# First expert inside the loop, token-list scatters in the last stage, edge loads of v in two parts, last output tiles one by one

### What does this kernel compute?

```python
# attention, per batch (2) and head (8), seq 576, head_dim 64
q_d, k_d, v_d = mean of q, k, v over groups of 4 positions
x = repeat(softmax(q_d k_d^T / 8) v_d, 4) + softmax(masked(|i-j| < 4, q k^T / 8)) v
# mixture: one expert per token
logits = x @ w_gate                       # 512 x 8
e, gate = argmax(logits), softmax(logits)[e]
# the first 288 tokens of each expert are kept, the others give 0
y = gate * (relu(x @ w1[e]) @ w2[e])      # w1: 512 x 1024, w2: 1024 x 512
# feed-forward
h = y @ w_in                              # 512 x 2048
out = (h * tanh(log1p(exp(min(h, 20))))) @ w_out   # softplus is h above 20
```

### What does the change do?

1. The four windows of v with 67 rows are loaded as 64 rows and 3 rows.
2. Expert 0 goes into the loop on ScalarE, VectorE and TensorE. The waits that held only for it are gone or hold for all experts, and the zeroing of x2L now counts in `s_yc`.
3. The nine scatters of the token list move behind the expert stage, between GpSimd's subtractions of the first sweep; that sweep is written out on GpSimd.
4. The first matmuls of the last stage wait for x2L chunk by chunk.
5. In the last step, `gL` is made in three parts of 128 tokens, each output tile has its own three matmuls, copy and scatter, and the middle copy goes to VectorE.

```diff
-                sp.dma_start(vwin[lo - r0:hi - r0, g, :].rearrange("p (h d) -> p h d", h=H),
-                             v[b, :, lo:hi, :].rearrange("h s d -> s h d")).then_inc(s_vw[b], 16)
+                for a, z in [(lo, hi)] if hi - lo == WIN else [(lo, lo + BLK), (lo + BLK, hi)]:
+                    sp.dma_start(vwin[a - r0:z - r0, g, :].rearrange("p (h d) -> p h d", h=H),
+                                 v[b, :, a:z, :].rearrange("h s d -> s h d")).then_inc(s_vw[b], 16)
@@ gpsimd
-            pool.wait_ge(s_slot, 1)
-            for t in range(NT):
-                pool.wait_ge(s_h, M1 * min(t, E - 1) + M1 // 2 + t // E)
+            def list_tokens(t):
+
                 pool.indirect_dma_start(tok_dram, bass.IndirectOffsetOnAxis(ap=slot[:, t:t + 1], axis=0),
                                         toku[:, t:t + 1], None).then_inc(s_tsc, 16)
...
-                    pool.wait_ge(s_ob, SWEEP * sweep + t + 1)
+                    if sweep < SWEEP - 1:
+                        pool.wait_ge(s_ob, SWEEP * sweep + t + 1)
+                    else:
+                        pool.wait_ge(s_lob[t], 1)
...
-            for sweep in range(SWEEP):
+            pool.wait_ge(s_slot, 1)
+            for i in range(MF):
+                lows(0, i // 4, i % 4)
+                if i < NT:
+                    list_tokens(i)
+            for sweep in range(1, SWEEP):
@@ scalar
-                    if first:
-                        act.wait_ge(s_yz, 2)
...
             act.wait_ge(s_tab, 1)
-            expert(0, True, False)
-            with act.Fori(1, E - 1) as e:
-                expert(e, False, False)
-            expert(E - 1, False, True)
+            act.wait_ge(s_yz, 1)
+            with act.Fori(0, E - 1) as e:
+                expert(e, False)
+            expert(E - 1, True)
...
-            out_copy(SWEEP - 1)
+            act.wait_ge(s_out, 16 * SWEEP * (SWEEP - 1))
+            for t in (0, 2):
+                act.wait_ge(s_lt, t + 1)
+                copy(ob[:, t, :], ps[:, out_bank(SWEEP - 1, t), :]).then_inc(s_lob[t], 1)
@@ vector
-            V.tensor_copy(x2L[:, :, :], nothing).then_inc(s_yz, 1)
+            V.tensor_copy(x2L[:, :, :], nothing).then_inc(s_yc, M2)
...
-            expert(0)
-            with dve.Fori(1, E) as e:
+            with dve.Fori(0, E) as e:
                 expert(e)
...
+                    if static and i - 2 == SWEEP * MF - 1:
+                        for t in range(SWEEP):
+                            toks_ = slice(t * P, (t + 1) * P)
+                            dve.wait_ge(s_gh, i - 1)
+                            low(gL[:, r2 % 2, toks_], ps[:, 3 + r2, toks_], gH[:, r2 % 2, toks_], s_lgl)
...
+            dve.wait_ge(s_out, 16 * SWEEP * (SWEEP - 1))
+            dve.wait_ge(s_lt, 2)
+            V.tensor_copy(ob[:, 1, :], ps[:, out_bank(SWEEP - 1, 1), :]).then_inc(s_lob[1], 1)
@@ tensor
                         if m == 0:
-                            pe.wait_ge(s_xe, K1 * e + (c + 1 if first else K1))
-                        elif first and c == 0 and m < 4:
-                            pe.wait_ge(s_xe, K1 * e + m + 1)
+                            pe.wait_ge(s_xe, K1 * e + c + 1)
...
-                if not first:
-                    pe.wait_ge(s_yc, e * M2)
+                pe.wait_ge(s_yc, (e + 1) * M2)
...
-            expert(0, True, False)
-            with pe.Fori(1, E - 1) as e:
-                expert(e, False, False)
-            expert(E - 1, False, True)
+            with pe.Fori(0, E - 1) as e:
+                expert(e, False)
+            expert(E - 1, True)
...
                 for c in range(K1):
+                    if static and i == 0:
+                        pe.wait_ge(s_yc, M2 * E + c + 1)
...
                 for t in range(SWEEP):
+                    if final:
+                        pe.wait_ge(s_lgl, t + 1)
...
+                    if final:
+                        last.then_inc(s_lt, 1)
+                if not final:
+                    last.then_inc(s_l2, 1)
...
-            pe.wait_ge(s_yc, M2 * E)
```

More of the change, by code:

```diff
@@ L233, in build @@
         s_e, s_out = sem("mish_residual"), sem("out_stored")
+        s_lgl = sem("last_g_low")
+        s_lt = sem("last_tiles_done")
+        s_lob = [sem(f"last_tile_copied{t}") for t in range(SWEEP)]
         block = ctx.enter_context(nc.Block())
@@ L546, in _ @@
                 wi_low(r, r)
-            for sweep in range(SWEEP):
+            pool.wait_ge(s_slot, 1)
[4 more added lines that the diff above has]
+            for sweep in range(1, SWEEP):
                 for r in range(4):
                     lows(sweep, 0, r)
-                if sweep:
-                    scatter_out(sweep - 1)
+                scatter_out(sweep - 1)
                 hi = MF // 4 if sweep < SWEEP - 1 else MF // 4 - 1
@@ L645, in _, with expert @@
                 xe_copy(0, c)
-            def expert(e, first, last):
+            def expert(e, last):
                 off = act.value_load(off_i[0:1, bass.ds(e, 1)], min_val=0, max_val=N)
@@ L958, in mish @@
                 if third:
-                    dve.wait_ge(s_gh, i - 1)
-                    low(gL[:, r2 % 2, :], ps[:, 3 + r2, 0:SW], gH[:, r2 % 2, :], s_gl)
+                    if static and i - 2 == SWEEP * MF - 1:
[3 more added lines that the diff above has]
+                            low(gL[:, r2 % 2, toks_], ps[:, 3 + r2, toks_], gH[:, r2 % 2, toks_], s_lgl)
+                    else:
+                        dve.wait_ge(s_gh, i - 1)
+                        low(gL[:, r2 % 2, :], ps[:, 3 + r2, 0:SW], gH[:, r2 % 2, :], s_gl)
                 if second:
@@ L1096, in attend @@
                     if t == 0:
-                        pe.wait_ge(s_vw[0], 16 * BPB)
+                        pe.wait_ge(s_vw[0], 16 * (BPB + 2))
                     if t == NT // 2:
-                        pe.wait_ge(s_vw[1], 16 * BPB)
+                        pe.wait_ge(s_vw[1], 16 * (BPB + 2))
                     if t in (0, NT // 2):
@@ L1230, in body, with hidden @@
                         pe.sem_inc(s_xt3, 1)
-                    hidden(e, first, w)
-                    result(e, first, last, w)
+                    hidden(e, w)
+                    result(e, last, w)
                 by_width(pe, tokens_of(pe, e), body)
-            def hidden(e, first, w):
+            def hidden(e, w):
                 for m in range(M1):
@@ L1242, in hidden, with result @@
                         if m == 0:
-                            pe.wait_ge(s_xe, K1 * e + (c + 1 if first else K1))
-                        elif first and c == 0 and m < 4:
-                            pe.wait_ge(s_xe, K1 * e + m + 1)
+                            pe.wait_ge(s_xe, K1 * e + c + 1)
                         last = mm(ps[:, m % 4, 0:w], w1_tile(c, m), xe[:, c, 0:w], c == 0, c == K1 - 1)
                     last.then_inc(s_h, 1)
-            def result(e, first, last_, w):
-                if not first:
-                    pe.wait_ge(s_yc, e * M2)
+            def result(e, last_, w):
+                pe.wait_ge(s_yc, (e + 1) * M2)
                 for c in range(M1):
@@ L1298, in ff_step, with emit2 @@
                 emit2(out_sweep, tile, rr, static and i % MF == 0, static and i % MF == MF - 1)
-            def emit2(sweep, tile, rr, first, last_):
+            def emit2(sweep, tile, rr, first, last_, final=False):
                 hi_, lo_ = woH[:, bass.ds(tile, 1), :], woL[:, bass.ds(tile, 1), :]
@@ L1310, in emit2 @@
                     last = mm(o, gL[:, rr % 2, toks_], hi_, False, last_)
-                last.then_inc(s_l2, 1)
-            pe.wait_ge(s_yc, M2 * E)
+                    if final:
+                        last.then_inc(s_lt, 1)
+                if not final:
+                    last.then_inc(s_l2, 1)
             pe.wait_ge(s_wol, E)
@@ L1321, in _ @@
             for i in range(SWEEP * MF - LAG, SWEEP * MF):
-                pe.wait_ge(s_gl, i + 1)
-                emit2(SWEEP - 1, i % MF, i % 4, False, i == SWEEP * MF - 1)
+                final = i == SWEEP * MF - 1
+                if not final:
+                    pe.wait_ge(s_gl, i + 1)
+                emit2(SWEEP - 1, i % MF, i % 4, False, final, final)
 _INS = ["q", "k", "v", "moe_w_gate", "moe_w1", "moe_w2", "moe2_w_in", "moe2_w_out"]
```

### What did one profiled run look like?

How to read it: one execution, slowest core, us unless ns; L and a number is a source line. 1 busy time by engine, 2 the same in 40 slices (tenths; PEclk the granted TensorE clock), 3 DMA queues, 4 the chain that set the end, 5 groups by cost and what they waited for, 6 DMA issues and landing times.

```text
span 519.2 us, 10098 instructions
## 1 busy us (share of the span) xinstructions
PE 461.8 (89%) x3622; PEld 428.7 (83%) x3623; DVE 287.6 (55%) x675; ACT 213.2 (41%) x462; POOL 128.0 (25%) x121
## 2 busy tenths in 40 slices
PE   7685999888857879959999979999999999999993
PEld 7675888777847879959999978999999999999982
DVE  2757699688210101101010128998888888888881
ACT  2223443451311313313222326665666655756541
POOL 8333412512000000000000133333335222253202
PEclk9978899898996989979999999999999999999998
DMA  9954548932665769958878751231214122141001
GB/s 194 181 104 96 115 89 313 355 141 77 211 166 184 229 189 294 288 184 269 273 263 246 209 103 63 81 80 42 82 41 143 43 78 63 60 139 43 0 1 61
DMA packets 71795, 75.17 MB, mean 145 GB/s; under 512 B 32712, under 2 KB 47432, under 8 KB 71752
## 3 DMA queue, kind: packets, MB, share of 16 engines
q1 hardware_dynamic: 70024, 69.85, 47.9%
q0 software_dynamic: 1728, 4.72, 2.4%
HBM read 65.12 MB, written 9.44 MB: 144 GB/s over the span
## 4 chain that ended last, share of the span: by engine, by line
PE 69%; DMA 9%; DVE 6%; SPq 6%; issue 6%; ACT 2%; POOL 0%; POOLq 0%; ACTq 0%; DVEq 0%
PE ps L995 66%; DMA x_by_expert<-x_sb 5%; SPq L364 4%; SPq L348 2%; DMA qk_tok<-in_k 2%; DMA raw<-in_moe_w_in 2%; PE ps L1212 1%; DMA xg<-x_by_expert 1%; DMA x_by_expert<-x_sb,xslot 1%; PE ps L1008 0%; DVE mx L789 0%; DVE pr L793 0%; DVE gL L919 0%; PE ps L1068 0%; DVE sm L799 0%
## 5 line engine op out<-in xcount | busy, mean ns | idle before, releaser
L995 PE MATMUL ps<-xe,raw 128*128 128x128 f32 (+2 forms) x512 | 77.2, 317 | 21.0 <-issue 20.8
L995 PEld LDWEIGHTS ps<-xe,raw 128*128 128x128 f32 x512 | 75.7, 208 | 22.2 <-issue 22.1
L523 POOL TENSOR_TENSOR wiL<-raw,wiH 128x512 fp32r<-128x512 f32 x48 | 61.9, 1291 | 123.8 <-DVE mg L972 111.4
L995 PE MATMUL ps<-hid,raw 128*128 128x128 f32 (+2 forms) x512 | 70.8, 297 | 0.0
L919 DVE TENSOR_TENSOR woL<-wo_in,woH 128x1024 f32 (+1 forms) x8 | 9.8, 1226 | 109.6 <-ACT woH L565 109.6
L995 PEld LDWEIGHTS ps<-hid,raw 128*128 128x128 f32 x512 | 69.0, 191 | 0.0
L995 PE MATMUL ps<-x2H,wiH 128*128 128x384 f32 x192 | 64.9, 338 | 2.7 <-DVE x2L L919 2.7
L995 PE MATMUL ps<-x2H,wiL 128*128 128x384 f32 x192 | 64.6, 336 | 0.0
L995 PE MATMUL ps<-x2L,wiH 128*128 128x384 f32 x192 | 64.4, 336 | 0.0
L995 PE MATMUL ps<-woH,gH 128*128 (+1 forms) x144 | 56.8, 394 | 2.2 <-DVE gL L919 2.2
L995 PE MATMUL ps<-woL,gH 128*128 (+1 forms) x144 | 56.6, 393 | 0.0
(11 more groups left out here) (127 smaller groups left out, 757.5 us busy)
## 6 DMA issues: line engine op xcount, KB each, us to landing
raw<-in_moe_w SPq DMA_DIRECT2D x32, 1024.0 KB, 7.6
raw<-in_moe_w_in SPq DMA_DIRECT2D x24, 512.0 KB, 3.6
x_by_expert<-x_sb SPq DMA_DIRECT2D x1, 4608.0 KB, 23.8
xg<-x_by_expert SPq DMA_DIRECT2D x8, 512.0 KB, 3.6
wo_in<-in_moe_w_out SPq DMA_DIRECT2D x8, 512.0 KB, 7.1
v<-in_v SPq DMA_DIRECT2D x4, 576.0 KB
qk_tok<-in_q SPq DMA_DIRECT2D x8, 256.0 KB, 5.6
qk_tok<-in_k SPq DMA_DIRECT2D x8, 256.0 KB, 5.0
```

What stands on the lines that cost most here:

```text
L523: nc.gpsimd.tensor_tensor(wiL[:, r, :, :], raw_wi_tile(r), wiH[:, r, :, :].bitcast(F32), ALU.subtract).then_inc(s_wil, 1)
L995: return T.matmul(out_, a, b, start=start, stop=stop, skip_group_check=True)
```

### How fast was the old version?

| | |
|---|---|
| median of 3 runs | 523.13 us (518.1 to 523.88) |
| profiled execution: time, span | 521.05 us, 519.2 us |
| PE busy | 461.8 us, 89% of the span |
| DVE, ACT, POOL busy | 55%, 41%, 25% of the span |
| granted TensorE clock, mean | 0.957 of full speed |
| chain that ended last | PE 69%, DMA 9%, DVE 6%, SyncE's queue 6%, issue 6%, ACT 2% |
| attention and routing | 0 to 133.9 us |
| experts | 133.9 to 308.6 us |
| last stage | 308.6 to 519.2 us |
| instruction loads (q8) | 30 packets, 0.49 MB |
| PE idle ahead of the last stage's first matmul | 2.7 us, ended by DVE's x2L |
| one matmul of that stage (384 columns) | 336 to 338 ns |

### What happened to the run time?

New time over old: 0.9658, so faster.

| | before | after |
|---|---|---|
| median | 521.5 us (518.1 to 523.88, 4 runs) | 503.6 us (500.42 to 506.04, 4 runs) |
| profiled execution: time, span | 521.05, 519.2 us | 505.88, 504.1 us |
| first matmul of expert 0 | 133.94 us | 130.06 us |
| first matmul of expert 0 to first of the last stage | 174.7 us | 163.8 us |
| from there to the end of the span | 210.6 us | 210.2 us |

The change makes the kernel faster: ratio 0.9658, 95% interval 0.9565 to 0.9751. The median falls by 17.9 us; the forecast was 11, with 505 to 519 us as its range. The kernel before varies between 512 and 525 us from execution to execution, and the ratios in this document count only the lower part of its runs, so medians of all runs are given beside them.

The account below looks back on a forecast made before the run. TensorE is busy for 89% of the span, so the change pays only where it idles. Terms of 5, 3.5, 1 and 1.5 us sum to 11 us: 523.1 - 11 = 512 us, range 505 to 519.

Parts of the forecast that it names:

- the term named first: Loads of v ahead of the experts: with 64+3 rows TensorE's 5.3 us wait for q and k goes, 5 us saved.
- the token list: Token-list scatters moved out of the expert stage: they leave a busy DMA stretch for one with room, 0 us.
- the loop: Expert loop: with expert 0 inside, the 9.31 us gap before expert 1 shrinks to the size of the other two, 3.5 us.
- the start of the last stage: Last stage starts on the first chunk of x2L, three 0.34 us matmuls of slack: 1 us saved.
- The 13.38 us issue: Load of v ahead of the expert buffer's zero fill: releases that fill, but VectorE's router chain ends later, so 0 us.
- a body of another width: Expert loop: TensorE's idle times before experts 1, 2 and 4 read as instruction fetches when the width changes; 9.31, 5.27, 5.94 us.
- the last tiles: End of the kernel: output scatters released singly start about 1.5 us earlier, 1.5 us saved.
- The opposite case: Each loop-body entry fetches anew, expert 0 pays 9.3 us, only 2.5 us saved: 530 us; chance of slower 0.04.

### Why was the prediction right in direction and wrong in size?

The forecast was 512 us, 11 us less than before, with a range from 505 to 519 us; measured were 503.6 us. (Of these 8.4 us, 1.6 lie in the starting value: the forecast took 523.1 us for the kernel before, of which a fourth run made 521.5.) The direction was right and so was the term named first; it and the token list were set too low, the loop and the start of the last stage too high.

**The main cause.** The 67-row loads of v hold up everything behind them in SyncE's queue. Split into 64 + 3 rows and nothing else changed, the kernel took 512.2 us where the kernel before, measured together with it, took 520.9: 8.7 us. Put back into the changed kernel as 67 rows, they raised it from 503.6 to 510.6 us: 7.0 us. That is some 40 to 50% of the 17.9 us, the largest single share. The trace of before shows the mechanism: the DMA rate lies flat at 18 GB/s around each of these loads, against 150 to 250 beside it; one later load of v took 13.38 us to issue, and a tile of q and k came 5.3 us late for TensorE. With the split all three are gone.

The flat rate is that of one DMA engine: between 45 and 46 us of the changed kernel with the 67-row loads put back, the rate was 18 GB/s and the mean busy share of the 16 engines 0.08, where one of 16 would be 0.06. The Trainium skill, in "DMA: Bandwidth & Descriptors", section "Why a DMA increments its semaphore by 16 and not by 1", says that a transfer runs on the largest number up to 16 that divides the slowest dimension of both sides. By that rule 67 rows, a prime, get one engine, 64 rows 16 and 70 rows 14. The traces agree for the 67 rows, by the share of 0.08; for 64 and 70 they show only that no such stretch is left, not how many engines ran.

**The first term was mis-sized.** I took the 5.3 us wait as the price of the 67-row loads and forecast 5 us. The first matmul of expert 0 came at 133.8 to 137.1 us in six traces with these loads (mean 135.1) and at 126.4 to 130.1 us in five without (mean 128.0): 7.1 us. Beyond the wait itself the matmuls of that stretch run slower: between 30 and 60 us TensorE was busy for 21.6 to 24.8 us at a granted clock of 0.77 to 0.89 of full speed in the six, and for 26.4 to 28.2 us at 0.89 to 1.00 in the five.

**The 13.38 us issue was given nothing.** The zero fill behind it is issued 14.9 us earlier in the changed kernel (56.87 against 71.73 us). In the kernel before it had landed by 95.5 us, and the chain on VectorE that sets the last x scatter ran until 125 us, so nothing in the traces speaks against giving it nothing; it was not tried by itself.

**The step that failed is the token list.** I wrote that it "leaves a busy DMA stretch for one with room: 0". Moved alone, it took the kernel from 521.2 to 513.5 us; put back into the changed kernel, it raised it from 503.6 to 507.8 us. So it is worth 4 to 8 us, the upper figure loosely measured, and with the loads of v 2 to 4 us above the forecast it is why the time lies below the range. The traces show two places where moving nine scatters of under 1 us each on GpSimd, off the critical path, saved TensorE time.

First, its idle time before expert 1, an instruction fetch, was shorter with the list out of the expert stage: 7.9 and 8.1 us against 9.3 to 10.7 with expert 0 ahead of the loop and all four bodies, 4.6 to 4.8 against 6.1 and 6.2 with expert 0 in it. Before expert 2 it was 3.4 and 5.0 against 5.3 to 5.4, and 3.4 to 3.7 against 3.8 and 4.1. How the list does this is open. It is not that a scatter is under way beside the fetch: in the kernel before, the packets of the first two scatters move between 142 and 144 and between 170 and 172 us, and the scatters have landed by 146 and 174 us, while the gaps lie at 149.3 to 158.7 and 179.9 to 185.2 us.

Second, the load of w_in for the last stage comes late: ScalarE waited 5.9 to 6.8 us for it in all six traces with the list in the expert stage, and 1.3 us in all five with the list moved; in three of the six TensorE then waited 3.3 to 4.0 us for the parts made from it, against 1.9 to 2.2 us in the five. Here two list scatters are under way beside the load. They took 4.7 to 8.2 us to land, where all nine land in 2.0 to 2.7 us once moved, and with the list put back into the changed kernel the second load of w_in, issued 2.8 us behind the last of them, took 9.06 us to land, where it takes 3.6 us in the changed kernel. The DMA engines were not busy meanwhile: between 286 and 288 us of that trace they moved 5 GB/s.

With expert 0 in the loop, the time from the first matmul of expert 0 to the last stage was 168.5 and 168.9 us with the list in it, and 163.7 to 164.0 us in the three traces with the list moved: 5 us. Why so small a scatter (128 entries of 4 bytes) holds other transfers up was not isolated. Both experiments with the list also changed whether GpSimd's first sweep is a loop or written out, which was not tried by itself, so a part of the 4 to 8 us can belong to that.

**The loop was over-valued, for a wrong reason.** I read the idle times before experts 1, 2 and 4 as the fetch of a body of another width, and gave 3.5 us to expert 0 in the loop. That they are fetches is borne out: of the ten instruction packets of 16 KB that the kernel before fetches on queue q8 between 134 and 275 us, nine lie in or within 1 us of the three gaps. (A packet doesn't always mean a gap: with the split loads alone three were fetched between 236 and 254 us while TensorE ran on.) Code size matters too: with the never-used body for width 288 removed, the packets between 200 and 275 us fell from 3 to 0, and the kernel from 520.9 to 513.6 us. That this time came out of the later gaps is not shown, since two traces with all four bodies had none before experts 3 to 7 either. That they go by width is wrong: experts of another width followed without a gap, and an expert of the same width with one. And the gap before expert 4 is no property of the kernel: a second execution of it had none there and 3.3 us before expert 6. The loop shortens the gaps before experts 1 and 2, from 7.9 and 5.0 to 4.6 and 3.4 us, and all five traces with expert 0 in the loop have 3.1 to 3.5 us before expert 6 with a slower clock behind it, against two of the six without. What is left is small: 1.9 us when added alone (and the ratio of that run, 1.0071, points the other way), 0.65 us when taken back, both about the 1.6 us by which two sets of the same kernel differ. No gain from the loop is shown. The moving gap also explains why the comparison of two traces misleads: the two profiled executions differ by 10.9 us in the expert stage, of which the 5.94 us before expert 4 and the 3.0 us of slow matmuls behind it came from an execution that happened to have them.

The Trainium skill, in "Runtime: NRT & Kernel Launch", section "Instruction fetch mechanics", says that engines fetch code in blocks of 16 KiB, in sequence, and that a taken branch out of the window held waits for a fetch. The packets in the trace are of that kind (29 with 0.48 MB in the changed kernel) and the gaps stand at branches, so the traces agree in kind; that a loop can also run without any fetch, as it did here from 200 to 275 us with three bodies, and from 174 to 268 us in one trace with four, shows that more of a loop stays in place than a reader would take from its remark on two cache lines.

**The last stage.** I gave 1 us to the chunk-wise wait for x2L and 1.5 us to the last tiles. The old end and the old wait together cost 1.1 us when put back. TensorE waited 2.06 us at the start of the last stage with the old wait and 2.18 us with the new, so that term is 0; in both traces the wait ended with nothing that the profile shows, and no longer with x2L. The slack was over-valued as well: a matmul there takes 0.34 us, but they start 0.17 to 0.18 us apart, so three give 0.5 us and not 1. The tail, from the start of the last gL to the end of the span, went from 10.5 to 9.0 us (519.2 - 508.72 and 504.1 - 495.13), the 1.5 us of the forecast, and it is back at 10.5 us with the old end put back.

**The sum.** Taken out of the changed kernel one at a time, the parts cost 7.0 (split loads), 4.2 (list), 0.65 (loop) and 1.1 us (end and x2L), 13 us; added to the kernel before, the first three gave 8.7, 7.7 and 1.9 us, 18.3 us. The measured 17.9 us lies in between. The forecast counted 5, 0, 3.5 and 2.5. The opposite case it named, 530 us because every entry to a loop body would fetch anew, did not occur: the kernels with expert 0 in the loop have 0.5 to 0.6 us of idle time ahead of its first w1 matmul, the others 0.2 to 0.3.

### What carries over to other kernels?

A flat, low DMA rate in the middle of a busy stretch is worth looking for first: here 67 rows instead of 64 or 70 cost 7 to 9 us through the queue behind them. Where an engine idles on nothing that the profile shows, look for instruction packets there, and count the size of its loops, dead bodies included: leaving one out was worth 7.4 us here. Small transfers off the critical path aren't free either: moving nine of them (with the first sweep on GpSimd written out) gave 4 to 8 us. And one trace is one execution: before a gap is priced, look at it in a second trace of the same kernel.

### What did the runs show of the hardware?

- A load whose row count was 67 ran at 18 GB/s; with 64 + 3 rows the same stretch moved 176 GB/s on average.
- TensorE stood idle for 3.1 to 10.7 us at a turn from one expert to the next, with instruction packets of 16 KB fetched at the same time; fetches without a stall occur too. Code that is never executed counts: without one body of four the kernel was 7.4 us faster.
- A 512 KB load issued 2.8 us behind the second of two scatters of 128 entries of 4 bytes took 9.06 us to land, against 3.6 us for the same load without them; between 286 and 288 us, within it, the DMA engines moved 5 GB/s.
- The place of a stall moved between two executions of the same kernel, from expert 4 to expert 6, and its times spread over 13 us (511.7 to 525.2) on one core.
- 64 matmuls of width 128 took 7.31 us with TensorE busy ahead of them and 8.8 to 10.3 us after an idle stretch of 3.4 to 5.9 us.
